# Attention, soft mixture of experts and SoLU layer in one kernel: the activation u is turned by VectorE through HBM from tile 5 on, h runs ahead, and TensorE gets products without a reader in its waits

### What does this kernel compute?

```python
def _moe_ref(x, phi, w1, w2):                 # x (3072, 512), 32 slots, 8 experts
    logits = x @ phi
    d = softmax over tokens of logits         # slot_input = d.T @ x
    h = np.maximum(slot_input[e] @ w1[e], 0.0)
    slot_out[e] = h @ w2[e]
    c = softmax over slots of logits
    return c @ slot_out

def _moe2_ref(x, w_in, w_out, g_ln):          # x (3072, 512), w_in (512, 1024), w_out (1024, 512)
    h = x @ w_in
    h_max = np.max(h, axis=-1, keepdims=True)
    e = np.exp(h - h_max)
    sm = e / (np.sum(e, axis=-1, keepdims=True) + 1e-09)
    solu = h * sm
    mu = np.mean(solu, axis=-1, keepdims=True)
    var = np.mean((solu - mu) ** 2, axis=-1, keepdims=True)
    ln = (solu - mu) / np.sqrt(var + 1e-06) * g_ln
    return (ln @ w_out).astype(np.float32)
```

### What does the change do?

- Tiles 0 to 4 are still transposed by TensorE. From tile 5 on VectorE turns u in blocks of 32 x 32 into `blocks`, one DMA writes these 512 KB to a buffer in HBM, and four DMAs read them back in turned order into `uT`. ScalarE makes utH from `uT`, and the low part utL is subtracted on GpSimd, in two operations of 128x512 for each tile, in place of VectorE.
- The order of the stage: in step i TensorE issues h of tile i and then all products of tile i - 4; u is turned in step i + 1, its high and low parts are made in step i + 3. Tiles 0 to 8 have an order written out by hand.
- The scaling of w_out by g moves into ScalarE's operation that makes Wh and into VectorE's that makes Wl; GpSimd has neither any more and stages ctile first.
- The products of tile 0 with Wl come after those with Wh and after h of tile 3 and the transposes of tile 1.
- `spin(n)` puts n float32 products on TensorE whose result nobody reads: one behind each of the last four experts of w2, two behind M, four behind h of tile 1, one behind the transposes of tile 0.

```diff
--- before.py
+++ after.py
...
@@ -116,6 +116,9 @@
         Wl = nc.alloc_sbuf_tensor_at("Wl", [P, FC2, DM], F32R, offset=RING + W_OUT * SLOT)
         Wh = nc.alloc_sbuf_tensor_at("Wh", [P, FC2, DM], F32R, offset=RING + 5 * SLOT)
         cT = nc.alloc_sbuf_tensor_at("cT", [P, TOK], F32R, offset=RING + W_CT * SLOT)
+
+        (blocks, uT), _ = layout(A, [("blocks", [P, 2, F2], F32), ("uT", [P, 2, 4, F2 // 4], F32)])
+        turned_dram = nc.dram_tensor("turned_dram", (2, P, F2), F32).ap()
         (Mst, Mtmp, e_sb, u_sb, junk, utH, utL, o_sb), used = layout(RING, [
...
+        BY_PE = 5
+        FIRST = 9
+
         def over_tiles(engine, step):
 
-            step(0, 0, True, False, False)
-            step(1, 1, True, True, False)
-            step(2, 0, True, True, True)
-            step(3, 1, True, True, True)
-            with engine.Fori(2, OT // 2) as j:
-                step(j * 2, 0, True, True, True)
-                step(j * 2 + 1, 1, True, True, True)
-            step(OT, 0, False, True, True)
-            step(OT + 1, 1, False, False, True)
+            step(FIRST, FIRST % 2)
+            with engine.Fori((FIRST + 1) // 2, OT // 2 - 1) as j:
+                step(j * 2, 0)
+                step(j * 2 + 1, 1)
+            for i in range(OT - 2, OT + 5):
+                step(i, i % 2)
+
...
+            def bounce(k, p):
+                sp.wait_ge(turned, k - (BY_PE - 1))
+                wait(sp, ut_in[p], k * 32 - 32 * halved(p))
+                sp.dma_start(turned_dram[p], blocks[:, p, :]).then_inc(sent[p], 16)
+                sp.wait_ge(sent[p], k * 8 - (8 * halved(p) - 16))
+                if not (isinstance(k, int) and k < BY_PE + 2):
+                    sp.wait_ge(lo_pool, k * 2 - (2 * BY_PE + 2))
+                for to in range(4):
+                    sp.dma_start(uT[to * 32:(to + 1) * 32, p],
+                                 turned_dram[p].rearrange("(q f) (to c) -> to f q c", q=4, to=4)[to])\
+                        .then_inc(ut_in[p], 16)
+
+            def tile(i, p):
+                pp = 1 - p
+                if has(i, 5):
+                    store(i - 5, pp)
+                if has(i, 1):
+                    bounce(i - 1, pp)
+
...
-            for c in range(W_ACT, FC2):
-                pool.wait_ge(wout_in[c // (FC2 // 2)], 16)
-                pool.tensor_scalar(wraw[:, c, :], wraw[:, c, :], g_sb[:, c:c + 1], None, ALU.mult)\
-                    .then_inc(w_scaled_pool, 1)
-            def lows(first, last):
-
-                for c in range(first, last):
-                    pool.wait_ge(w_high, c + 1)
-                    pool.tensor_tensor(Wl[:, c, :], wraw[:, c, :], Wh[:, c, :].bitcast(F32), ALU.subtract)\
-                        .then_inc(w_low, 1)
-
-            lows(0, 1)
+            def low(k, p):
+
+                for half in range(2):
+                    cs = slice(4 * half, 4 * half + 4)
+                    pool.wait_ge(hi_done, k * 2 + (1 + half))
+                    pool.wait_ge(y_ready, k - 1)
+                    pool.tensor_tensor(utL[:, p, cs, :].rearrange("k c (q t) -> k c q t", q=4),
+                                       uT[:, p].rearrange("k q (c t) -> k c q t", c=FC2)[:, cs],
+                                       utH[:, p, cs, :].bitcast(F32).rearrange("k c (q t) -> k c q t", q=4),
+                                       ALU.subtract).then_inc(lo_pool, 1)
...
+            def scales(k, p):
+
+                pool.wait_ge(sq_done, k + 1)
...
+                wait(pool, y_evac, k - 1)
+                pool.tensor_tensor(scale[:, p, :], st[:, 4:5], cst[:, 3:4], ALU.pow).then_inc(s_ready, 1)
+
+            def restage(i):
+                pool.wait_ge(h_ready, i - 1)
+                stage(i, i % 2)
+
+            def tile(i, p):
+                pp = 1 - p
+                if has(i, -1) and not (isinstance(i, int) and i + 1 >= OT):
+                    pool.wait_ge(h_ready, i)
+                    stage(i + 1, pp)
+                if has(i, 3):
+                    low(i - 3, pp)
+                if has(i, 1):
+                    scales(i - 1, pp)
 
             pool.wait_ge(ct_out, NG)
-            pool.wait_ge(m_sum, 2)
             for i in range(2):
...
+            for i in range(2, 5):
+                restage(i)
+            scales(0, 0)
+            for k in range(1, 6):
+                scales(k, k % 2)
+                if k < 5:
+                    restage(k + 4)
+            restage(FIRST)
+            scales(6, 0)
+            low(BY_PE, BY_PE % 2)
+            scales(7, 1)
             over_tiles(pool, tile)
...
             def prepare(first, last):
 
                 for c in range(first, last):
-                    if c < W_ACT:
-                        act.wait_ge(wout_in[c // (FC2 // 2)], 16)
-                        act.activation(wraw[:, c, :], wraw[:, c, :], ACT.Copy, scale=g_sb[:, c:c + 1])\
-                            .then_inc(w_scaled_act, 1)
-                        act.wait_ge(w_scaled_act, c + 1)
-                    else:
-                        act.wait_ge(w_scaled_pool, c - W_ACT + 1)
-                    act.activation(Wh[:, c, :], wraw[:, c, :], ACT.Copy).then_inc(w_high, 1)
+                    act.wait_ge(wout_in[c // (FC2 // 2)], 16)
+                    act.activation(Wh[:, c, :], wraw[:, c, :], ACT.Copy, scale=g_sb[:, c:c + 1]).then_inc(w_high, 1)
 
             act.wait_ge(m_mm, 2)
             act.activation(Mpart[:, 512:1024], psum[:, 1, :], ACT.Copy).then_inc(m_part_act, 1)
-            prepare(0, 1)
...
-
...
+            def high(k, p):
+
+                act.wait_ge(ut_in[p], k * 32 - (32 * halved(p) - 64))
+                act.wait_ge(y_ready, k - 1)
+                for half in range(2):
+                    cs = slice(4 * half, 4 * half + 4)
+                    act.activation(utH[:, p, cs, :].rearrange("k c (q t) -> k c q t", q=4),
+                                   uT[:, p].rearrange("k q (c t) -> k c q t", c=FC2)[:, cs], ACT.Copy)\
+                        .then_inc(hi_done, 1)
+
+            def evacuate(k, p):
+
+                act.wait_ge(y_ready, k + 1)
+                act.wait_ge(s_ready, k + 1)
+                wait(act, stored[p], k * 8 - 8 * p)
+                act.activation(o_sb[:, p, :], psum[:, 6 + p, :], ACT.Copy, scale=scale[:, p, :]).then_inc(y_evac, 1)
+
+            def tile(i, p):
+                pp = 1 - p
+                if has(i, 5):
+                    evacuate(i - 5, pp)
+                if has(i, 0):
+                    exps(i, p)
+                if has(i, 3):
+                    high(i - 3, pp)
+                if has(i, 1):
+                    squares(i - 1, pp)
...
+            def w_lows(first, last):
+
+                for c in range(first, last):
+                    dve.wait_ge(w_high, c + 1)
+                    dve.scalar_tensor_tensor(out=Wl[:, c, :], in0=wraw[:, c, :], scalar=g_sb[:, c:c + 1],
+                                             in1=Wh[:, c, :].bitcast(F32), op0=ALU.mult, op1=ALU.subtract)\
+                        .then_inc(w_low, 1)
+
...
+            def centre(i, p):
+
+                dve.wait_ge(mean_done, i + 1)
+                dve.tensor_scalar(u_sb[:, p, :], u_sb[:, p, :], negmean[:, p, :], None, ALU.add).then_inc(uc_ready, 1)
+
+            def turn(k, p):
+
+                dve.wait_ge(uc_ready, k + 1)
+                if not (isinstance(k, int) and k < BY_PE + 2):
+                    dve.wait_ge(sent[p], k * 8 - 8 * halved(p))
+                dve.transpose(blocks[:, p, :].rearrange("f (to c t) -> f c to t", to=4, c=FC2),
+                              u_sb[:, p, :].rearrange("t (c to f) -> t c to f", c=FC2, to=4)).then_inc(turned, 1)
+
+            def tile(i, p):
                 pp = 1 - p
-                hb = psum[:, 2 * p:2 * p + 2, :].rearrange("p a b -> p (a b)")
-                if h:
-                    dve.wait_ge(h_ready, i + 1)
-                    dve.tensor_reduce(negmax[:, p, :], hb, AX.X, ALU.max, negate=True).then_inc(nm_ready, 1)
-                if t:
-                    low(i, 0, pp)
-                if h:
...
@@ -810,6 +974,11 @@
                                         c4[:, 4 * g + n].rearrange("t a s -> t (a s)"), ident)
                 last.then_inc(ct_turned, 1)
 
+            def spin(n):
+
+                for _ in range(n):
+                    pe.matmul(psum[:, 7, :], ident, L[:, 0:16, :].rearrange("t a s -> t (a s)"), start=True, stop=True)
+
             pe.wait_ge(h1_picked, 4)
             for e in range(E):
                 n = E + e
@@ -823,6 +992,8 @@
                     last = pe.matmul(psum[j * NS:(j + 1) * NS, 6, :], h1z[:, e, c, :], w[:, c, :],
                                      start=(e == 0 and c < 4), stop=(e == E - 1 and c >= 4), skip_group_check=True)
                 last.then_inc(w_used, 1)
+                if e >= E // 2:
+                    spin(1)
             pe.wait_ge(y2_out, 1)
             pe.wait_ge(ct_out, NG)
             for c in range(DC):
@@ -840,47 +1011,94 @@
```

(265 more changed lines are left out.)

20 lines of the change are left out of this document (18 added, 2 removed).

### Where does the old version spend its time?

How to read it: one execution, slowest core, us unless ns; L and a number is a source line. 1 busy time by engine, 2 the same in 40 slices (tenths; PEclk the granted TensorE clock), 3 DMA queues, 4 the chain that set the end, 5 groups by cost and what they waited for, 6 DMA issues and landing times.

```text
span 372.6 us, 11118 instructions
## 1 busy us (share of the span) xinstructions
PE 307.8 (83%) x4588; PEld 226.2 (61%) x4588; DVE 179.7 (48%) x291; ACT 159.3 (43%) x269; POOL 92.9 (25%) x220
## 2 busy tenths in 40 slices
PE   1485769778888579997734999999999999999995
PEld 1364546556565332331312788888888888888884
DVE  0444335455462148200126665766757757657540
ACT  1223223444434322130066456556556565565551
POOL 3131111131310000000078332332422423324220
PEclk9997588999998988999685699999999999999999
DMA  7979877999996898999900010010010110100101
GB/s 313 360 251 357 302 246 264 337 367 381 419 366 204 328 396 296 429 429 411 394 11 0 0 59 29 28 56 28 28 56 28 47 38 28 56 28 28 56 30 57
DMA packets 14617, 70.23 MB, mean 188 GB/s; under 512 B 1536, under 2 KB 1664, under 8 KB 12928
## 3 DMA queue, kind: packets, MB, share of 16 engines
q1 hardware_dynamic: 14592, 69.87, 49.1%
HBM read 63.58 MB, written 6.29 MB: 188 GB/s over the span
## 4 chain that ended last, share of the span: by engine, by line
PE 60%; issue 29%; DMA 4%; POOL 2%; DVE 2%; ACT 2%; SPq 0%; POOLq 0%; ACTq 0%
PE psum L864 36%; PE psum L878 5%; PE psum L616 5%; PE psum L650 3%; PE psum L687 3%; PE psum L851 3%; PE psum L635 2%; DMA qk<-in_qk_dram 2%; DMA fixed<-in_fixed_dram 2%; POOL wraw L303 1%; PE psum L627 1%; PE psum L674 1%; POOL kW L292 1%; ACT e_sb L434 1%; DVE negmax L587 1%
## 5 line engine op out<-in xcount | busy, mean ns | idle before, releaser
L864 PE MATMUL psum<-Wh,utH 128*128 128x512 f32 x192 | 77.9, 406 | 0.8 <-DVE utL L578 0.8
L864 PE MATMUL psum<-Wl,utH 128*128 128x512 f32 x192 | 75.9, 395 | 0.0
L864 PE MATMUL psum<-Wh,utL 128*128 128x512 f32 x192 | 75.7, 394 | 0.0
L578 DVE TENSOR_TENSOR utL<-psum,utH 128x512 fp32r<-128x512 f32 x48 | 33.1, 691 | 56.8 <-ACT utH L443 56.8
L434 ACT ACTIVATE e_sb<-psum,negmax 128x1024 f32<-128x1024 f32 x24 | 26.8, 1117 | 37.8 <-DVE negmax L587 37.8
L864 PEld LDWEIGHTS psum<-Wh,utH 128*128 128x128 f32 x192 | 36.6, 191 | 8.3 <-DVE utL L578 1.5
L864 PEld LDWEIGHTS psum<-Wl,utH 128*128 128x128 f32 x192 | 36.6, 191 | 7.9
L292 POOL COPY kW<-qk 128x1344 f32<-128x1344 f32 x16 | 21.0, 1310 | 80.6 <-DMA qk<-in_qk_dram 80.6
L864 PEld LDWEIGHTS psum<-Wh,utL 128*128 128x128 f32 x192 | 36.7, 191 | 6.9
L616 PE MATMUL psum<-kW,qk 64*32 64x64 f32 x1536 | 22.9, 261 | 15.4 <-DMA fixed<-in_fixed_dram 7.8
L465 DVE TENSOR_REDUCE nmax<-psum 128x12 f32<-128x768 f32 x16 | 15.3, 957 | 37.7 <-PE psum L616 37.7
(11 more groups left out here) (110 smaller groups left out, 418.0 us busy)
## 6 DMA issues: line engine op xcount, KB each, us to landing
qk<-in_qk_dram SPq DMA_DIRECT2D x16, 784.0 KB, 7.3
vW<-in_v_dram SPq DMA_DIRECT2D x16, 780.0 KB, 6.3
ring<-in_w_dram SPq DMA_DIRECT2D x24, 512.0 KB, 7.2
slot<-in_w_dram SPq DMA_DIRECT2D x6, 2048.0 KB, 11.4
ring<-in_w_dram SPq DMA_DIRECT2D x3, 2048.0 KB, 12.5
out_dram<-o_sb SPq DMA_DIRECT2D x24, 256.0 KB, 2.0
slot<-in_w_dram SPq DMA_DIRECT2D x2, 1024.0 KB, 11.5
w_in_sb<-in_w_in_dram SPq DMA_DIRECT2D x2, 1024.0 KB, 16.0
```

The lines of the kernel that those rows point to most:

```text
L578: dve.tensor_tensor(utL[:, pp, cs, :].rearrange("p c t -> p (c t)"), psum[:, 4 + half, :], utH[:, pp, cs, :].bitcast(F32).rearrange("p c t ...
L864: last = pe.matmul(psum[:, 6 + p, :], a[:, p, c, :], w[:, c, :], start=(c == 0 and a is utH and w is Wh), stop=(c == FC2 - 1 and w is Wl))
```

### What were the times without the change?

| what | us |
| --- | --- |
| time, median of 3 runs (lowest, highest) | 379.55 (375.2, 382.85) |
| profiled execution: its own time | 374.38 |
| profiled execution: span of the profile | 372.6 |
| last expert products (w2) start | 177.91 |
| first product of h starts | 194.63 |
| first product with Wh starts | 205.13 |
| last product with Wl starts | 368.32 |
| TensorE busy in 188 to 212 (24.00 us) | 11.86, granted clock 0.64 |
| TensorE busy in 230 to 290 (60.00 us) | 60.00, granted clock 1.00 |
| VectorE, ScalarE, GpSimd busy in 230 to 290 | 38.91, 36.18, 19.05 |
| exponential (128x1024), mean of one | 1.117 |
| u = h * e, and maximum of h (128x1024), mean of one | 1.214 each |
| centring of u (128x1024), at 289.04 | 0.74 |
| store of one output tile (256 KB), issue to landing | 2.0 |

### What was expected?

The prediction took TensorE to bound the kernel in the last stage. Its terms, 16.7 (transposes) - 5 (longer period) + 4.5 (earlier start) + 2 (clock and fill) = 18, led from 379.6 to about 361.5 us, range 353 to 371.

### What happened to the run time?

Run time went up by 14.5%.

The kernel became slower: 432.25 us, median of 4 runs (430.2 to 433.33), beside 378.56 for the kernel before on the same chip. The ratio is 1.145, 95% interval 1.134 to 1.155. The forecast was 361.5 us.

What follows compares the result with a forecast made beforehand.

Steps and rivals of the forecast that it cites:

- TensorE needs 5.9 us a tile from tile 5 on, if nobody else becomes slower: Last stage: without eight transposes (0.88 us) a tile falls from 6.78 to 5.9 us; 19 tiles gain 16.7 us.
- GpSimd is the candidate: From tile 5 on, GpSimd might set the pace: low parts 2.65, row scale about 2.0, ctile 0.75, 5.4 us a tile.
- The rival that the prediction priced: GpSimd, with strided operands and contention, needs over 7.8 us a tile; some 390 us in all; chance of slower 0.05.
- contention makes the tile 6.1 to 6.3 us: GpSimd's low parts and VectorE slow one another, so the period is 6.1 to 6.3 instead of 5.9, costing 5 us.
- the trip through HBM had two steps of slack: Turned u's way through HBM has two steps of slack beyond its few microseconds; store and tail stay as they are.
- the first products start 4.5 us earlier, clock and fill bring 1 to 3 more: Start of stage: h's ctile wait goes, first products at 200.5 for 205.1; held-up clock and denser tiles 0 to 4 add 1 to 3.
- The turn on VectorE: VectorE's turn of u was estimated at 1.2 us, like other passes over 1024 elements.
- 16.7 - 5: Last stage: 16.7 us gained by dropping transposes in 19 tiles, less 5 us for a period of 6.1 to 6.3.

### Why was the prediction wrong?

**The cause of the slowdown is one wait of GpSimd that became a loop through all engines.** GpSimd computes for each tile a row scale of 128 values, with a power as the last step, and ScalarE multiplies by it when it evacuates the output from psum. The row scale has two buffers. The power that writes one must wait until the output of two tiles earlier has been evacuated. Before the change the products ran two steps behind h, and GpSimd took this power in the same late step. The change lets the products run four steps behind h but computes the scale one step behind it. So the power of tile k waits for products that TensorE makes a step later, and since GpSimd works in order, the next ctile (which h needs) and the next low parts (which the products need) wait behind it. Products, evacuation, power, ctile, low part follow one another instead of running side by side. With four scale buffers instead of two the kernel took 357.9 us; with two buffers and the power merely moved behind the low parts in GpSimd's order it took 359.3; with neither it took 432.3. The second of these leaves the loop unrolled by two, so the unrolling by four that went with the four buffers is not what gained. The wait ahead of the power was 109.2 us in all, 5.82 in a typical tile.

**Step "TensorE needs 5.9 us a tile from tile 5 on, if nobody else becomes slower": the size was right, the condition failed.** The prediction took the transposes off (0.88 us for each of 19 tiles) on condition that nobody else sets the pace. It checked the other engines by their work per tile and never followed the waits from tile to tile. That is the step that failed. The size is right: with four scale buffers the first tiles took 5.9 us, and with the reads issued later as well all of them from 250 to 325 us. The measured tile of the changed kernel was 10.26 us, against 6.78 before: about 5.45 for 24 products at full clock, 3.2 from the end of one tile's products to the start of the next, and 1.6 because the first products after the gap ran at half clock. The last term is measured: with float32 products put into the gap, the 24 products took 5.45 us at a granted clock of 1.00, instead of 7.05, and the kernel took 416.4 us (one run).

Here every tile ends in a gap of about 3.2 us, and the granted clock is 0.50 behind each. The Trainium skill, on the page TensorE: Matmul & The Clock Gate, in the section on HAM oscillation, describes the same pattern for a kernel that waits for a DMA between tiles: each tile starts cold again. The trace agrees, with products 0.43 us apart behind the gap and 0.23 later.

**Step "GpSimd is the candidate": the right engine for the wrong reason.** It was named as the one that might be overloaded, with 5.4 us of work a tile. Its low parts cost 1.27 us each, close to the 1.33 assumed, and it was busy for only 24.7 us in 60 of the slow kernel. The rival that the prediction priced, over 7.8 us of work a tile and some 390 us in all, did not happen either (its own terms, 379.6 + 22 - 6, add up to 396). GpSimd was not slow but blocked.

**Step "contention makes the tile 6.1 to 6.3 us": the number came true with the wait removed, by another cause.** This is luck, and with it part of the closeness of the total. With four scale buffers the later tiles took 6.3 us. When SyncE's queue was made to issue each tile's reads without waiting for the write it had just issued, the tile fell to 5.9 us, with the work of GpSimd and VectorE unchanged. So the sequence of SyncE, which issues the DMAs (store, write, about 3.5 us until it has landed, four reads), set the pace. The statement that the trip through HBM had two steps of slack held for its latency and missed this: the queue has to come round once a tile. The later reads brought no lower time, 360.1 us: a wait of 4.5 us at the first tile that goes through HBM, with slow products behind it, cost what the other tiles gained. GpSimd did become slower in the dense stage, a pair of low parts took 3.0 us at a tile of 5.9 and 2.5 in the slow kernel, but this cost TensorE nothing, which was busy for 75.00 of 75 us beside it. Whether VectorE or the heavier DMA traffic slowed GpSimd, no run separates.

The GPSIMD Engine Reference of the Trainium skill, section Engine selection, puts two-input elementwise work on GpSimd at about twice VectorE's time. The rows agree: 1.27 us for a low part of 128x512 on GpSimd, 0.69 on VectorE, though VectorE reads one of its inputs from psum.

**Step "the first products start 4.5 us earlier, clock and fill bring 1 to 3 more": right in sum for the stretch ahead of the stage.** From the start of the w2 products to the first product of tile 0 it took 37.3 us instead of 44.0, 6.7 less, and the first h no longer waits 6.5 us for ctile. On the clock the first product came at 204.74 us and not at the forecast 200.5, because the w2 products began 6.3 us later in that trace. The products without a reader have 1 to 3 us of the 6.7: without them, on the kernel with four scale buffers, the stretch took 39.7 us, and in the five traces with them 36.7 to 38.8. The times of 360.3 us without and 357.9 with them do not separate the two, since their ranges overlap. That the clock or a denser fill gained anything in tiles 0 to 4 is not shown: from the first product with Wh to the last product it took 151.3 us without the products and 151.6 with them. The turn on VectorE took 1.24 us, as estimated.

The forecast of 361.5 us is thus close to what the kernel does without that one wait (357.9 and 359.3 us), and it was 71 us off for the kernel as changed. With four scale buffers the stage, from the first product with Wh to the last product, took 151.6 us instead of 163.2, so 11.6 less where the prediction had 16.7 - 5.

### What carries over to other kernels?

When a pipeline is made deeper, go through every buffer that is written early and read late, and compare its number of copies with the new distance in tiles; the smallest one counts too, here a single column of 128 values. Then read each in-order engine's list as a list: a wait costs what stands behind it, not what the waiting instruction is worth. If a buffer can't be made deeper, moving its writer behind the work that others need may be enough. In the profile the sign is idle time of tens of us ahead of a tiny operation on an engine that is not busy, ended by the last stage of the pipeline.

### What did the runs show of the hardware that was not expected?

- A float32 product of 128x512 takes two instructions and about 0.76 us at a granted clock of 1.00 (eight instructions from 291.50 to 294.53), and a float32r product of the same size 0.23. The estimate before the run was 0.45.
- Four reads of 128 KB take SyncE 1.74 us to issue, and a write of 512 KB to HBM took about 3.5 us to land, so one queue that stores, writes, waits and reads was itself a stage of 6.2 us on average.
- Traffic of 212 to 220 GB/s, from the trip through HBM and the stores, did not slow TensorE: it was busy for 75.00 of 75 us beside it.
